# Low parts of queries and late keys made by TensorE, last products of a side job moved, last low weights by VectorE

### What does this kernel compute?

```python
# q, k, v: (2, 8, 576, 64) float32
scores = q @ k.T / sqrt(64)
kth = partition(scores, -32)[..., -32]                      # the 32nd largest of each row
attn = softmax(where(scores >= kth, scores, -1e9))
x = (attn @ v) laid out as (1152, 512)
# layer 1: 8 experts, each token goes to one
logits = x @ w_gate + modality_bias[modality_id]; e = argmax(logits)
x = gate[e] * (relu(x @ w1[e]) @ w2[e])
# layer 2: 4 experts, all applied to all tokens
out = sum_e p[:, e] * (relu(x @ w1b[e]) @ w2b[e])
```

### What does the change do?

The high part of a query tile is now the rounding of the turned raw tile. Its low part is made in PSUM: minus identity times the high part, plus the turned raw tile (four float32 products with the identity), and ScalarE copies it out. The same is done for the keys of tiles 5 to 8, which VectorE split before. GpSimd no longer splits queries, and its first add waits for VectorE's first maximum. In the drain the last two down products of side slot 3 move behind the last ranks, two fillers go, ten fillers become four and eight become five; three of four parts of the next weights are loaded before those two products are done. The first low part of the last layer-1-to-2 weights is made by VectorE instead of GpSimd.

```diff
@@ gpsimd
-            def split_q(t):
-                pool.wait_ge(q_rounded, t + 1)
-                nc.gpsimd.tensor_tensor(q_raw[:, :, :], q_raw[:, :, :], f32(q_high[:, :, :]), ALU.subtract).then_inc(q_split, 1)
...
+            pool.wait_ge(high_made, 1)
             add_both(0)
...
             def last_stored(slots):
-                pool.wait_ge(w1_high, ke * DC + 1)
-                nc.gpsimd.tensor_tensor(w1l[:, 0:1, :], w1_raw[:, 0:1, :], f32(w1h[:, 0:1, :]), ALU.subtract).then_inc(w1_split, 1)
                 store_slot(slots - 1)
@@ scalar
-            def round_q(t):
-                act.wait_ge(q_loaded, t * 32 + 32)
-                nc.scalar.activation(q_high[:, :, :], q_raw[:, :, :], ACT.Copy).then_inc(q_rounded, 1)
...
+            def key_rest(t):
+                act.wait_ge(k_taken, t - SPLIT)
+                (b, dst, src), = key_parts(t)
+                nc.scalar.activation(kTl[b][:, :, dst], four(bank[:, key_bank(t), :])[:, :, src], ACT.Copy).then_inc(k_split, 1)
...
-            round_q(0)
+            act.wait_ge(c_ident, 2)
+            nc.scalar.activation(minus[:, :], ident[:, :], ACT.Copy, scale=-1.0).then_inc(minus_made, 1)
...
-                split_high(0, w2_raw, w2h, w2_loaded, w2_high, (2, 3))
+                split_high(0, w2_raw, w2h, w2_loaded, w2_high, (2,))
+                last_y()
+                split_high(0, w2_raw, w2h, w2_loaded, w2_high, (3,))
@@ vector
                 find_thresholds(g0, between, work_beside)
-                if g0 < 4:
-                    for t in range(SPLIT + 1 + g0, SPLIT + 3 + g0):
-                        key_low(t)
...
             def last_slot(s):
-                dve.wait_ge(w1_split, ke * DC + 1 + BASE)
-                split_low(ke, w1_raw, w1h, w1l, w1_high, w1_split, (1,))
+                split_low(ke, w1_raw, w1h, w1l, w1_high, w1_split, (0, 1))
                 copy_y(s - 1)
                 split_low(ke, w1_raw, w1h, w1l, w1_high, w1_split, (2, 3))
@@ tensor
+            def q_rest(t):
+                pe.wait_ge(minus_made, 1)
+                take_turn("ql", t)
+                highs = [qTh[:, t % 2]] + ([mixed_h[:, :, :]] if t == SPLIT else [])
+                for i, high in enumerate(highs):
+                    nc.tensor.matmul(four(bank[:, TXB, :]), minus[:, :], high, start=(i == 0), stop=False)
+                for c in range(4):
+                    last = nc.tensor.matmul(bank[:, TXB, c * P:(c + 1) * P], q_raw[:, 2 * c:2 * c + 2, :].rearrange("p h d -> p (h d)"), ident[:, :], start=False, stop=(c == 3))
+                last.then_inc(turn_made, 1)
+
+            def key_rest(t):
+                pe.wait_ge(k_high, t + 1)
+                (b, dst, src), = key_parts(t)
+                nc.tensor.matmul(four(bank[:, key_bank(t), :]), minus[:, :], kTh[b][:, :, dst], start=True, stop=False)
+                for c in range(4):
+                    last = nc.tensor.matmul(bank[:, key_bank(t), c * P:(c + 1) * P], k_raw[:, t, 2 * c:2 * c + 2, :].rearrange("p h d -> p (h d)"), ident[:, :], start=False, stop=(c == 3))
+                last.then_inc(k_taken, 1)
...
                 a_down(SPREAD - 1, (0, 1, 2, 3, 4, 5))
-                yield from clock.until(HEADS + 2)
+                yield from clock.until(1001)
                 a_down(SPREAD - 1, (6, 7))
-                yield from clock.until(1001)
...
                 if high is not None:
-                    q_transposes(high, "qh")
+                    q_transposes(high)
                 if low is not None:
-                    q_transposes(low, "ql")
+                    q_rest(low)
...
+                if 3 <= p < 3 + T - 1 - SPLIT:
+                    key_rest(SPLIT - 2 + p)
...
+                if logits_at(p) == T - 2:
+                    x_logits(T - 2)
                 if 0 <= p - AV_LAG < HEADS:
                     att_times_v(p - AV_LAG)
                 if p == HEADS + 1:
                     advance(work_beside)
-                if logits_at(p) == T - 2:
-                    x_logits(T - 2)
-                if p - TR_LAG == HEADS - 2:
-                    fill(MB + 1, 2)
...
             clock.now = 1001
             advance(work_beside)
-            fill(MB + 1, 10)
+            fill(MB + 1, 4)
             sum_tokens(GB)
...
-            fill(MB + 1, 8)
+            fill(MB + 1, 5)
             turn_slot(0)
@@ sync
-                    sp.wait_ge(a_d, SPREAD)
-                    first_down(range(DC))
+                    sp.wait_ge(a_most_d, 1)
+                    first_down(range(DC - 1))
                 keep_x(T - 1)
...
+                    sp.wait_ge(a_d, SPREAD)
+                    first_down((DC - 1,))
```

More of the change, by code:

```diff
@@ L194, in attention_and_experts @@
         q_raw = keys[1].take("q_raw", [P, H, D])
-        q_high = keys[1].take("q_high", [P, H, D], F32R)
+        minus = keys[1].take("minus", [P, P], F32R)
         tops = keys[1].take("tops", [P, 2, 2, 9 * 8])
@@ L331, in attention_and_experts @@
         k_split = sem("k_split")
+        k_taken = sem("k_taken")
         v_loaded = sem("v_loaded")
         q_loaded = sem("q_loaded")
-        q_rounded = sem("q_rounded")
-        q_split = sem("q_split")
+        minus_made = sem("minus_made")
         small_loaded = sem("small_loaded")
@@ L388, in attention_and_experts @@
         a_d = sem("a_d")
+        a_most_d = sem("a_most_d")
         a_ys = sem("a_ys")
@@ L534, in a_load1 @@
                     sp.wait_ge(GA.experts_made, 2)
-                    sp.wait_ge(k_made, T)
+                    sp.wait_ge(k_taken, T - 1 - SPLIT)
                 else:
@@ L670, in _ @@
                                     pattern=[[-1, P]], channel_multiplier=1).then_inc(c_ident, 1)
-            def split_q(t):
-                pool.wait_ge(q_rounded, t + 1)
-                nc.gpsimd.tensor_tensor(q_raw[:, :, :], q_raw[:, :, :], f32(q_high[:, :, :]), ALU.subtract).then_inc(q_split, 1)
-            split_q(0)
             for b in range(B):
@@ L789, in _ @@
                     continue
-                if g == 0:
-                    split_q(1)
                 mask(g)
[L793 to L796, removed]
                 if g % 2 == 1 and g // 2 + 2 < HEADS // 2:
@@ L1018, in beside, with last_y @@
                         early_high(3)
-                yield from clock.until(A_START + A_STEP * SPREAD - 2)
+            def last_y():
                 a_copy_y(SPREAD - 1)
@@ L1090, in step @@
                         exponent(g)
-                if p % H == (3 if p < H else 1) and p // H + 1 < T:
-                    round_q(p // H + 1)
                 if p == H:
@@ L1771, in take_turn, with q_transposes @@
                     pe.wait_ge(turn_read, turn_use[kind, i] - 1)
[L1773 to L1777, removed]
+            def q_transposes(t):
+                pe.wait_ge(q_loaded, t * 32 + 32)
+                take_turn("qh", t)
+                transposes(TXB, lambda c: q_raw[:, 2 * c:2 * c + 2, :].rearrange("p h d -> p (h d)")).then_inc(turn_made, 1)
+            def q_rest(t):
[14 more added lines that the diff above has]
+                last.then_inc(k_taken, 1)
             def transpose_att(g):
@@ L1914, in a_down @@
                     last.then_inc(a_d, 1)
+                elif f == FC - 3 and s == SPREAD - 1:
+                    last.then_inc(a_most_d, 1)
             def dense_products(p):
@@ L2059, in _ @@
                 key_transposes(t)
-            q_transposes(0, "qh")
+            q_transposes(0)
             key_transposes(SPLIT)
-            q_transposes(0, "ql")
+            q_rest(0)
             unread(SB, 3)
```

### What did one profiled run look like?

One profiled execution on the slowest core, in us unless ns is written; L12 is line 12 of the kernel. 1 busy time (PEld: TensorE's weight loads), 2 busy tenths in 40 slices (PEclk: granted clock), 3 DMA queues, 4 the chain that ended last, 5 costly groups with the idle time before them and its releaser, 6 DMA issues.

```text
span 876.8 us, 13829 instructions
## 1 busy us (share of the span) xinstructions
PE 830.0 (95%) x4765; PEld 696.5 (79%) x4765; DVE 520.6 (59%) x1479; ACT 370.6 (42%) x691; POOL 276.1 (31%) x243
## 2 busy tenths in 40 slices
PE   6799999988999999799999999999999999999998
PEld 5677778765666766677787899899988989899886
DVE  6999999999999999654534343242232313242111
ACT  4667767566776977343525123032021203032000
POOL 5686775667685878113012200000000000000000
PEclk9699999988999999889999999999999999999999
DMA  9420000052163522377252500220020200000001
GB/s 198 129 85 25 13 13 25 23 195 70 66 244 112 209 75 83 123 241 288 63 202 75 217 1 1 96 96 1 1 97 0 96 0 0 0 0 0 36 24 48
DMA packets 56454, 71.70 MB, mean 82 GB/s; under 512 B 33728, under 2 KB 33728, under 8 KB 56384
## 3 DMA queue, kind: packets, MB, share of 16 engines
q1 hardware_dynamic: 50784, 58.52, 20.1%
q0 software_dynamic: 3376, 11.54, 3.8%
q10 hardware_dynamic: 2224, 0.79, 0.4%
HBM read 59.30 MB, written 11.53 MB: 81 GB/s over the span
## 4 chain that ended last, share of the span: by engine, by line
PE 58%; DVE 30%; issue 6%; ACT 4%; POOL 1%; DMA 1%; ACTq 0%; SPq 0%; DVEq 0%; POOLq 0%
PE bank L1759 17%; PE bank L1761 17%; PE bank L1760 17%; DVE tops L1261 9%; DVE high_left L1269 8%; DVE tops L1265 5%; DVE pair_low L1269 3%; PE bank L1754 2%; PE bank L1912 1%; PE bank L1820 1%; PE bank L1937 1%; ACT w2h L1029 1%; DVE pair_high L1251 1%; DVE tops L1308 1%; ACT w1h L1029 1%
## 5 line engine op out<-in xcount | busy, mean ns | idle before, releaser
L1759 PE MATMUL bank<-xT,w1h 128*128 128x384 f32 x384 | 128.8, 336 | 2.6 <-POOL w1l L863 2.1
L1166 ACT ACTIVATE hT<-bank 128x384 fp32r<-128x384 f32 x96 | 46.9, 492 | 194.5 <-PE bank L1761 194.4
L1761 PE MATMUL bank<-xT,w1h 128*128 128x384 f32 x384 | 128.4, 334 | 0.0
L1760 PE MATMUL bank<-xT,w1l 128*128 128x384 f32 x384 | 128.3, 334 | 0.0
L1696 DVE SCALAR_TENSOR_TENSOR hT<-bank,hT 128x384 fp32r<-128x384 f32 x96 | 52.7, 556 | 126.1 <-ACT hT L1166 125.7
L1761 PE MATMUL bank<-w2l,hT 128*128 128x512 f32 x288 | 112.2, 390 | 0.0
L1760 PE MATMUL bank<-w2h,hT 128*128 128x512 f32 x288 | 112.2, 390 | 0.0
L1759 PE MATMUL bank<-w2h,hT 128*128 128x512 f32 x288 | 112.1, 389 | 0.0
L1820 PE MATMUL bank<-v_one,attT 128*128 128x65 f32 (+1 forms) x800 | 91.8, 272 | 17.8 <-ACT av L944 17.4
L1820 PEld LDWEIGHTS bank<-v_one,attT 128*128 128x128 f32 (+1 forms) x800 | 84.7, 187 | 27.9 <-ACT attT L933 22.1
L744 POOL TENSOR_TENSOR att<-ex,sc 128x576 f32<-128x576 f32 x70 | 99.0, 1414 | 16.3 <-ACT sc L925 6.8
(11 more groups left out here) (302 smaller groups left out, 1590.9 us busy)
## 6 DMA issues: line engine op xcount, KB each, us to landing
w_raw<-in_moe_w_dram SPq DMA_DIRECT2D x84, 512.0 KB, 5.7
q_raw<-in_q_dram SPq DMA_DIRECT2D x18, 128.0 KB, 3.2
v_one<-in_v_dram SPq DMA_DIRECT2D x18, 128.0 KB, 3.2
out_dram<-x_tok SPq DMA_DIRECT2D x9, 256.0 KB, 2.0
w_early<-in_moe_w_dram SPq DMA_DIRECT2D x4, 512.0 KB, 8.0
y_dram<-zero POOLq DMA_DIRECT2D x2, 896.0 KB, 7.1
y_dram<-b_ys POOLq DMA_DIRECT2D x7, 256.0 KB, 4.0
k_raw<-in_k_dram SPq DMA_DIRECT2D x6, 256.0 KB, 4.0
```

Of the source, the lines that this page charges most:

```text
L1166: nc.scalar.activation(hTh(b)[:, f, :], bank[:, HB + f % 4, 0:BW], ACT.Relu).then_inc(h_high, 1)
L1759: nc.tensor.matmul(dst, high_lhs, high_rhs, start=start, stop=False)
L1760: nc.tensor.matmul(dst, low_lhs, high_rhs, start=False, stop=False)
L1761: return nc.tensor.matmul(dst, high_lhs, low_rhs, start=False, stop=stop)
```

### What were the times without the change?

| what | value |
|---|---|
| time, median of 3 runs | 877.99 us (876.91 to 879.05) |
| the profiled execution's own time | 878.53 us |
| its span, mean granted TensorE clock | 876.8 us, 0.965 |
| busy over the span: TensorE, VectorE, ScalarE, GpSimd | 95%, 59%, 42%, 31% |
| busy from 22 to 60 us: TensorE, VectorE, ScalarE, GpSimd | 30.70, 37.86, 24.36, 28.05 us, clock 0.76 |
| busy from 100 to 200 us: the same | 93.22, 99.48, 68.76, 65.30 us, clock 0.91 |
| busy from 360 to 400 us: the same | 34.36, 26.85, 17.88, 6.66 us, clock 0.87 |
| granted clock from 364 to 368, 368 to 372, 372 to 376, 376 to 380 us | 0.57, 0.90, 0.50, 0.74 |
| VectorE, low part of the keys: 128x512 | 0.68 us, x8 |
| GpSimd, low part of a query tile: 128x512 | 1.27 us, x9 |

### What was predicted before the run?

VectorE was taken to set the pace up to about 354 us and TensorE in the drain. The terms summed to -7.1 us, of which 6.5 was kept, giving 871.5 us, range 868 to 876.

### Did it help?

The edit saved 0.88% of the run time.

| | kernel before | kernel after |
|---|---|---|
| time, median (lowest to highest) | 877.88 us (876.25 to 879.05, 6 runs) | 869.97 us (868.11 to 872.79, 6 runs) |
| ratio of the times, 95% interval | | 0.9912 (0.9895 to 0.9929) |
| the profiled execution's own time | 878.53 us | 871.76 us |
| its span, granted clock | 876.8 us, 0.965 | 870.0 us, 0.973 |

The change makes the kernel 7.9 us faster, 0.88%. The runs of the kernel after spread over 4.7 us, those of the kernel before over 2.8 us; the profiled one is among the slower of the kernel after, so its trace shows 6.8 us of the gain.

A forecast was written before the change was run, and what follows sets the result against it.

The forecast's parts named there:

- VectorE's list in attention: Up to about 354 us: what leaves VectorE comes off the time nearly whole; splits, first add and start together -3.2 us.
- The four key splits: Attention: four lower key halves leave VectorE, a pair taking 1.19 us, so 2.4 us is gained.
- The query splits leaving GpSimd: Attention: nine query splits that leave ScalarE and GpSimd are off the path, so no gain was counted.
- GpSimd's first add: Start: it waits for the first pair_high, a maximum that took 1.86 us beside it and 0.66 next; 1.2 us gained.
- 0.4 us lost at the start: Start: the longer way to the query's low part costs 0.7 us, of which VectorE's small steps hide 0.3.
- The order of the drain: Drain: two down products (1.7 us) and two fillers (0.56 us) no longer precede the last two heads' transposes: -2.1 us.
- The moved down products: Drain: they stand where ten fillers stood, before VectorE's tables are ready, which costs nothing.
- Three fewer fillers before the first slot: Before the first slot's transposes: they give back up to 1.4 us, the gather probably takes half: -0.7 us.
- The last low weights: First dense product: waits 2.05 us for GpSimd's part taking 2.36 us; on VectorE it takes 1.22: -1.1 us.
- The way to a slower kernel: First slot: fewer fillers leave TensorE at 1.2 GHz, 48 products slow, +9.6 us, 881 us; slower given 0.06.
- The kept reserve of 0.6 us: Whole kernel: of the summed -7.1 us only 6.5 is kept, to allow for new waits.

### Why was the prediction right, and where it was not?

The prediction was 871.5 us; 869.97 us was measured, 7.9 us less than before. The main cause is a sum of three separate cuts in the path. By the medians the largest is the attention stage, in which VectorE's list sets the pace: with the new query and key low parts alone the kernel took 875.45 us against 878.50, 3.05 us less (1.1 to 3.8 by the interval). The second is the drain: with its new order, fillers and loads alone it took 876.12 us, 2.4 us less (1.3 to 3.2). The third is the last low weights: between the first slot and the dense layer the four kernels in which GpSimd makes the first part need 95.3 to 96.2 us, the four in which VectorE does 94.3 to 94.6, 1.25 us less in the mean. Together 6.7 us of the 7.9 by these measures; the rest lies within their intervals.

**VectorE's list in attention, predicted 3.2 us less in all: the sum fits, what it is made of does not.** The four key splits were said to be worth 2.4 us. VectorE's list is shorter by that much: with them given back the first two rounds of a pair of heads take 9.96 us each, and 8.75 us is what a round takes without. But the whole kernel then took only 0.6 us more (870.55), and with the old query path given back 0.2 us more (870.15), both inside the noise. The two halves together saved 3.05 in the old kernel. From the first to the last threshold it is 323.10 us with old keys alone and 324.89 with old queries alone, against 328.22 and 327.16 with both old and 322.81 to 325.11 with both new. So either half seems to bring most of it alone, and they do not add up; these are single executions, and how the gain divides stays open.

The prediction took each microsecond off VectorE's list as nearly one off the time. It comes off the start of the next round, and what follows depends on where GpSimd's operations then fall. In the kernel after, the third maximum of two tiles took 1.57 us instead of 0.74 because a GpSimd add ran from 39.92 to 41.33 us, and 0.8 us of the gain was gone. The last 128x512 multiplication of VectorE takes 1.93 to 1.94 us in the four kernels with old queries or old keys and 2.65 to 2.68 in the four with both new. The code of attention is the same in the kernel after and in the one with the old drain, and yet they are the two ends of that last range. So the cut is real and its size moves by some 2 us.

**The query splits leaving GpSimd, taken as off the path: this step failed.** From the first to the last threshold VectorE's 34 maxima of two tiles take 31.3 to 31.7 us in the three kernels with the splits and 28.1 to 30.2 in the five without, 2.5 us less in the mean, as much as the key splits. While the key splits still stand on VectorE this is on the path: with new queries and old keys the first to the last threshold takes 323.10 us against 327.16 and 328.22 with both old, and that kernel's time is 870.55 us, where an estimate for both old with the rest of the change is 874.9 (the 876.12 of the new drain alone less the 1.25 of the low weights). With the key splits gone the time shows nothing of it (870.15 against 869.97), so it cannot simply be added to the others. Which GpSimd operation lengthens which maximum was not followed through the stage.

The Trainium skill, page "SBUF — State Buffer", section "Who interferes with whom", says that a VectorE instruction with two SBUF inputs contends with a GpSimd instruction that reads SBUF, and that whichever issues first blocks the other. The traces agree: VectorE's maximum took 1.57 us behind an add that had started 0.45 us before it, and the add took 1.99 us instead of 1.42 where the maximum had started 0.04 us before. MAX8, with one input, takes 0.44 to 0.46 us in all of them.

**GpSimd's first add, predicted 1.2 us less by its new wait, with 0.4 us lost at the start: the sum is near, but the wait is not needed.** Together they were to bring 0.8 us to the first threshold, and it comes 0.53 us earlier (23.77 against 24.30). The first maximum did fall from 1.86 to 0.76 us. In the kernel with the old query path and the new wait the first threshold comes at 23.37 us against 24.30, 0.9 us earlier, and the new query path costs 0.4 us of that (23.77), as predicted. But with the new path and the wait taken out the maximum took 0.76 us as well (23.80). There the later start does the same: VectorE used to finish its small steps after GpSimd had begun its add, and with the longer path both are released by the same score copy. Wait and later start each free the maximum, and they do not add up.

**The order of the drain, predicted 2.1 us less: right.** The two down products and two fillers did stand in the way of the last heads. From the last threshold to the division of the last heads the kernels with the old drain need 5.4 to 5.9 us and those with the new one 3.5 to 4.05, 2.0 us less in the mean.

**The moved down products, predicted to cost nothing behind the last ranks: this step failed, by a small amount.** The prediction took them at their old length. TensorE's granted clock falls from 1.00 to 0.50 (1.2 GHz) between 358 and 359 us, while TensorE runs narrow products with waits between them (busy for 2.94 us from 356 to 360), and so before the rank products. The profile of the kernel before has the same fall in its drain, 0.57 from 364 to 368 us, but behind the rank products. In the kernel after the rank products take 0.60 and 0.58 us instead of 0.39 and 0.37, and VectorE waits 0.84 us for them instead of 0.43. The down products took 3.76 us instead of 1.88 and with the four fillers behind them held the token sums back by 0.9 us. From the last ranks' input (hot_last) to the token numbers it is 7.47 us, before 6.82: 0.41 of these 0.65 us are the rank products' and 0.23 the late token sums'. The rest of their delay is hidden by a weight split of VectorE that stands ahead of the token numbers. In three other kernels with the new drain (old keys, old queries, or the whole attention old) all of it is hidden there: from VectorE's last input of the token sums (b_row_hot) to the token numbers it is 2.77 us, as before the change, and 3.00 in the kernel after.

**Three fewer fillers before the first slot, predicted 0.7 us less: right, a little small.** From the token numbers to the first slot's low part the kernel after needs 6.94 us and the kernel before 7.86, 0.9 us less. The size is not fixed: the kernel with the attention part alone keeps all eight fillers and needs 7.08, as they begin 1.8 us behind the token numbers instead of 2.6.

**The last low weights, predicted 1.1 us less: right.** TensorE's wait fell from 2.05 to 0.93 us; with the GpSimd form given back it is 2.10.

**The way to a slower kernel, a clock that stays at 1.2 GHz through the first slot: did not come.** The clock was 0.59 from 368 to 372 us and 0.98 from 372 to 376, where the first slot's products start, 0.23 us apart as before. No kernel has fewer than five fillers there, so how many are needed is not shown.

The kept reserve of 0.6 us for new waits was not needed: the sum of the terms was 7.1 us. That it comes so near to 7.9 is in part luck, as the attention term left out the query splits and counted the others in full, and the two errors partly cancel.

### What carries over to other kernels?

- Where one engine's list sets the pace and shares its operands' way with another engine, the length of a cut does not give its worth, and work taken off the other engine can be worth as much. Judge a cut by the median of several runs and by the span between two fixed points, since one piece given back can look free (0.2 and 0.6 us here) though the pieces together bring 3.
- Fillers and movable work can stand in front of a waiting chain, and then they are paid for; look at each one for what it delays. When real work is moved to where fillers stood, take its duration at the clock that the stretch has, here twice as long. The profile before the change showed that clock.
- Before an order is forced by a new wait, ask who starts first without it.

### What did the runs show of the hardware?

- The same instructions of attention, in kernels whose code differs only from about 350 us on, took 322.8 to 325.1 us from first to last threshold. The loss sits in two-input operations of VectorE: the maximum takes 0.74 us in most rounds and up to 1.9 us in some, and a multiplication of 128x512 (x_cur) 0.67 us at best and up to 2.68.
- A blocked operation is booked as a long one, but it need not be the one that is looked at. In the kernel with the new drain alone the first maximum shows 0.76 us and starts at 15.02 us, just behind the end of GpSimd's add (13.46 + 1.43 us), and the loss is in the small addition before it, which takes 1.32 us where it takes 0.23 in the kernel before:

```profile
13.66 1.32 DVE L1249 TENSOR_TENSOR bias_t<-bias_t,bias_s 128x72 f32<-128x72 f32 x1
15.02 0.76 DVE L1259 TENSOR_TENSOR pair_high<-sc 128x576 f32<-128x576 f32 x1
```

- TensorE stopped for 1.69 us in the dense layer of one kernel, and for 0.35 us before the same product in another, for a reason that the profile doesn't name.
